# Attention, then two MLPs: a head's products with v moved into later steps of the next head

**Profiler page.** The page is one execution under the profiler, slowest core; times in us unless marked ns, Lnnn a source line. Parts: engine busy times, 40 slices in busy tenths (PEclk is TensorE's granted clock), DMA queues, the critical chain, the costliest instruction groups (busy, mean ns, idle before and its releaser), DMA issues.

```text
span 829.3 us, 14809 instructions
## 1 busy us (share of the span) xinstructions
PE 797.5 (96%) x4652; PEld 733.5 (88%) x4652; DVE 535.4 (65%) x1224; ACT 372.5 (45%) x853; POOL 290.4 (35%) x304
## 2 busy tenths in 40 slices
PE   6898999999899999999999999999999999999998
PEld 4777878787799999999999999999998888888886
DVE  6788888888879853443443344344446888888872
ACT  6788888888811211111111111111115566666643
POOL 5888889899765310010010002000455311111100
PEclk9999999999999999999999999999999999999999
DMA  6756656565354210010010021000130333333341
GB/s 174 172 136 169 160 163 175 151 164 146 104 165 143 72 29 1 1 39 1 1 39 1 1 37 28 0 1 1 39 140 29 124 115 136 137 127 134 127 140 51
DMA packets 63852, 74.06 MB, mean 89 GB/s; under 512 B 25856, under 2 KB 46976, under 8 KB 63808
## 3 DMA queue, kind: packets, MB, share of 16 engines
q1 hardware_dynamic: 63808, 73.48, 30.9%
HBM read 59.61 MB, written 13.84 MB: 89 GB/s over the span
## 4 chain that ended last, share of the span: by engine, by line
PE 88%; DVE 4%; issue 3%; POOL 2%; DMA 1%; SPq 1%; ACT 1%; DVEq 1%; POOLq 0%
PE bank L1144 23%; PE bank L1200 16%; PE bank L1241 11%; PE bank L1263 8%; PE bank L1204 8%; PE bank L1126 7%; PE bank L1103 5%; PE bank L1266 4%; PE bank L1090 3%; PE bank L1086 3%; DVE ptl L882 2%; PE bank L1089 1%; POOL w2outl L635 1%; DMA dec<-cum_scratch 1%; DMA ident<-in_ident_in 0%
## 5 line engine op out<-in xcount | busy, mean ns | idle before, releaser
L731 ACT ACTIVATE slope_h<-bank 128x384 f32<-128x384 f32 x96 | 47.2, 492 | 316.7 <-PE bank L1144 276.8
L966 DVE TENSOR_TENSOR g<-bank,slope_h 128x384 f32<-128x384 f32 x96 | 53.4, 556 | 188.5 <-ACT slope_h L731 188.5
L1200 PE MATMUL bank<-gh,wouth 128*128 128x384 f32 x384 | 128.5, 335 | 0.4 <-DVE xT L978 0.3
L1144 PE MATMUL bank<-xh,winh 128*128 128x384 f32 x384 | 128.5, 335 | 0.0
L1200 PE MATMUL bank<-gh,woutl 128*128 128x384 f32 x384 | 128.3, 334 | 0.0
L1144 PE MATMUL bank<-xl,winh 128*128 128x384 f32 x384 | 128.3, 334 | 0.0
L1144 PE MATMUL bank<-xh,winl 128*128 128x384 f32 x384 | 128.3, 334 | 0.0
L673 ACT ACTIVATE sc<-sc,negmax 128x128 f32<-128x128 f32 (+4 forms) x160 | 95.8, 599 | 18.1 <-DVE negmax L876 18.0
L882 DVE TENSOR_TENSOR ptl<-bank,pth 128x128 fp32r<-128x128 f32 (+4 forms) x160 | 78.0, 488 | 29.5 <-ACT pth L682 28.8
L564 POOL TENSOR_TENSOR xT<-xT,xl 128x384 f32<-128x384 f32 x20 | 21.7, 1114 | 209.4 <-DMA xl<-rinv_scratch 209.4
L876 DVE CUSTOM_DVE_ANT_0 sc<-bank,dec 128x128 f32<-128x128 f32 (+4 forms) x160 | 85.6, 535 | 6.2 <-PE bank L1090 3.4
(11 more groups left out here) (111 smaller groups left out, 1709.1 us busy)
## 6 DMA issues: line engine op xcount, KB each, us to landing
qk_raw<-in_qkT SPq DMA_DIRECT2D x64, 288.0 KB, 4.1
dec<-cum_scratch SPq DMA_DIRECT2D x31, 288.0 KB, 3.5
y_scratch<-yq SPq DMA_DIRECT2D x17, 512.0 KB, 2.6
yT<-y_scratch SPq DMA_DIRECT2D x68, 128.0 KB, 2.6
win_raw<-in_w_in SPq DMA_DIRECT2D x24, 256.0 KB, 2.9
wout_raw<-in_w_out SPq DMA_DIRECT2D x18, 256.0 KB, 2.6
out_x<-o_t SPq DMA_DIRECT2D x18, 256.0 KB, 2.9
v_raw<-in_v SPq DMA_DIRECT2D x32, 128.0 KB, 3.0
```

Of the source, the lines that this page charges most:

```text
L1144: last = mm(o, w[:, n, k, :], x[:, k, :], start=(m == 0), stop=(m == len(passes) - 1))
L1200: mm(bank[:, 4 + k, 0:CH], w[:, n, P * k:P * k + P], gh[n % 2][:], start=(n == 0 and w is wouth), stop=False)
```

**Old kernel.**

- median of three runs: 831.84 us
- profiled execution's own time: 831.16 us
- its span: 829.3 us
- TensorE busy: 797.5 us, 96% of the span
- VectorE busy: 535.4 us, 65%
- ScalarE busy: 372.5 us, 45%
- GpSimd busy: 290.4 us, 35%
- granted TensorE clock: full speed in the whole span

**Reference program.**

```python
# attention: 4 batches x 8 heads = 32 heads, 576 tokens, head_dim 64
scores = (1.0 / np.sqrt(D)) * np.matmul(q, k.transpose(0, 1, 3, 2))
cum = np.cumsum(np.log(np.clip(f, 0.0001, 1.0)), axis=-1)
decay = cum[:, :, :, None] - cum[:, :, None, :]
scores = np.where(causal, -1000000000.0, scores + decay)   # causal: above the diagonal
scores = scores - np.max(scores, axis=-1, keepdims=True)
attn = np.exp(scores)
attn = attn / (np.sum(attn, axis=-1, keepdims=True) + 1e-09)
attn_out = np.matmul(attn, v)
# first MLP (2304 tokens, 512 -> 2048 -> 512), second MLP (512 -> 1024 -> 512)
h = x @ w_in;  x = np.maximum(0.01 * h, h) @ w_out
h = x @ w_in2; e = np.exp(h - h_max); solu = h * e / (e.sum() + 1e-09)
out = (layernorm(solu) * g_ln) @ w_out2
```

**Change tried.** Every product with v of a head is made in the next head, ahead of the turns: the early half in its step 2 (k % QB == 1), the late half in its steps 4 and 5. The read-outs and combines move with them, and after the last pair the early half of the last head and one more combine are done outside the loop.

```diff
@@ ScalarE, pair()
-                    if k == 0 and not first:
+                    if k == 1 and not first:
                         copy_low(hp - 1, 1, 0)
-                    if k == 3 and not first:
+                    if k == 4 and not first:
                         copy_low(hp - 1, 1, 1)
-                    if k == 5:
+                    if k == QB + 1:
                         copy_low(hp, 0, 0)
-                    if k == 8:
+                    if k == QB + 4:
                         copy_low(hp, 0, 1)
@@ VectorE, pair()
                     if k == 1 and not first:
+                        combine(hp - 1, 0, 1)
+                    if k == 2 and not first:
                         combine(hp - 1, 1, 0)
-                    if k == 4 and not first:
+                    if k == QB + 1 and not first:
                         combine(hp - 1, 1, 1)
-                    if k == 6:
+                    if k == QB + 2:
                         combine(hp, 0, 0)
-                    if k == 9:
-                        combine(hp, 0, 1)
                     lower(hp, k)
@@ VectorE, after the last pair
+            combine(PAIRS - 1, 0, 1)
             combine(PAIRS - 1, 1, 0)
             combine(PAIRS - 1, 1, 1)
@@ TensorE
-            LATE_HALF = ((), (0, 1, 2), (3, 4), (), ())
-            EARLY_HALF = ((), (), (), (0, 1), ())
+            EARLY_KEYS = -(-PV_COLS[0][1] // P)
+            EARLY_STEP = 1
+            LATE_HALF = ((), (), (), (0, 1, 2), (3, 4))
...
+            def early_half(hp, k, first):
+
+                if k % QB == EARLY_STEP:
+                    for j in range(EARLY_KEYS):
+                        if k >= QB:
+                            weigh(hp, 0, 0, j)
+                        elif not first:
+                            weigh(hp - 1, 1, 0, j)
+
             def pair(hp, first, last):
...
-                    if k % QB in (1, 2):
-                        late_half(hp, k, first)
+                    early_half(hp, k, first)
+                    late_half(hp, k, first)
                     turn(hp, k, first)
-                    for j in EARLY_HALF[k % QB]:
-                        weigh(hp, k // QB, 0, j)
...
             pair(PAIRS - 1, False, True)
+            for j in range(EARLY_KEYS):
+                weigh(PAIRS - 1, 1, 0, j)
             hidden(0, 0, 1, True)
```

**Effect.** Change in run time: -0.46%.

The changed kernel takes 828.48 us, the median of 15 runs (827.04 to 832.13 us); the kernel before takes 831.95 us in 15 runs (830.41 to 836.51 us). The ratio is 0.9954, with a 95% interval from 0.9938 to 0.997.

The account below looks back on a forecast made before the run. TensorE was taken to nearly set the pace, held by one wait, with GpSimd limiting later pairs. Gains of 7 + 2 + 0 + 1 = 10 us, less 0.5, gave 822.3 us, range 817.5 to 828.5 us.

Parts of the forecast that it names:

- The removed wait: TensorE's wait in each head's second step for the previous head's fifth-block low part: 17.3 us over 32 heads, about 1.08 per pair.
- a gain of 2 us: Pairs 8 to 11: only 0.5 us per pair can be had, 2 us in all, because GpSimd limits.
- GpSimd's floor of 12.86 us a pair: Pairs 8 to 11: GpSimd takes 13.35 us per pair with 0.49 idle, so it cannot go below 12.86 us.
- about 1 us of lead: From pair 12 on: GpSimd, with no idle, gives nothing for three pairs, apart from about 1 us its buffers allow.
- the 0.2 us per pair taken back: VectorE's second and third steps of a head get a combine each, ahead of awaited low parts; priced at 0.2 us per pair.
- the steady pair's 0.9 us: Gain booked for each of pairs 0 to 7: the wait of about 1.08 us less 0.2 us taken back.
- 7 us for pairs 0 to 7: The first eight pairs at 0.9 us each, forecast as 7 us in all.
- The last pair: End of attention: with no next-pair split on GpSimd to limit it, this pair gives about 1 us.
- later weight splits: After the last v split, which starts later: 0.5 us taken off the gain for this and the weight splits behind it.

**Why the prediction was right in direction and too large.**

**The main cause of the measured outcome.** The kernel got faster because TensorE no longer waits for the fifth block's low part before the late products with v. That wait was 17.3 us over the 32 heads, 1.08 us per pair of heads, and it is absent after the change. But a pair in steady state (pairs 2 to 7, mean) fell only from 13.36 to 12.89 us, by 0.46 us. Now TensorE runs right behind the chain through ScalarE (read-out, exponential, upper) and VectorE (first low part, combine). In the trace it waits for the low part ahead of the third block's turn (0.23 us once in two heads, with 0.3 to 0.4 us of idle weight load), and the late half starts 0.12 us or so behind the end of the combine that frees its bank. With VectorE's combines cut to 32 columns a pair took 12.46 us, with ScalarE's read-outs cut to 32 columns 12.49 us and with both 12.37 us, against 12.87 us without either. So work on these two engines holds back 0.50 us a pair, against 0.62 us of missing gain. Less of it on either engine alone is worth about 0.4 us, as both lie on one chain; which of its links counts for how much stays open. The columns cut are not a cure, as most sums are left out with them; they show that next come TensorE's own stream, at 12.49 us with short read-outs, and GpSimd, at 12.37 us with both. In the profiled executions pairs 2 to 13 gave 5.7 us, and the start and the end of attention and the MLPs lost 3.7 us of it, the start by a lower TensorE clock above all.

**What was right.** The forecast was faster, and the ratio is 0.9954 (0.9938 to 0.997). The removed wait was named and it is gone. For pairs 8 to 11 a gain of 2 us was forecast, with GpSimd's floor of 12.86 us a pair, and 1.97 us was measured. That is in part luck: these pairs ran at the same 12.87 us as those before them, in which GpSimd has less to do, so this kernel does not show GpSimd setting their pace. That its floor lies near there is shown with combines and read-outs both cut: its q splits then come 12.37 us a pair up to pair 7 and 12.8 us a pair in pairs 8 to 11. For pairs 12 to 14 the forecast allowed about 1 us of lead in its text and put 0 into its sum. Measured were 0.98 us in pairs 12 and 13 and a loss of 0.17 us in pair 14: GpSimd's splits already took 13.4 to 13.5 us a pair, but the blocks kept 12.87 us, out of its lead; in pair 14 TensorE waits 0.3 us for a q split.

**First step that failed: the 0.2 us per pair taken back.** The forecast saw that TensorE's first steps of a head become light while VectorE's get a combine each, and priced that at 0.2 us. Measured are 1.08 - 0.46 = 0.62 us, which over pairs 2 to 7 makes 2.78 us where 0.9 us a pair had been booked. The price had been set without following one block around the engines. Busy times of 11.44 and 11.78 of 13.40 us on VectorE and ScalarE left little room for work that comes in clumps.

**Second step that failed: the steady pair's 0.9 us booked for pairs 0 and 1 too.** The forecast gave 7 us for pairs 0 to 7. Pairs 2 to 7 gave 2.78 us, and pairs 0 and 1, instead of about 1.8 us gained, lost 1.76 us in the profiled executions. One reason is that pair 0 does not have the wait that the change removes, because TensorE is held by GpSimd's split of the second head's q, and in pair 1 the kernel before waits for something else, the decay rows:

```profile
37.05 0.29 DVE L876 CUSTOM_DVE_ANT_0 sc<-bank,dec 128x128 f32<-128x128 f32 x1 [2.66 <-DMA dec<-cum_scratch]
```

With the decay rows loaded earlier, pair 1 took 13.36 us in the kernel before and 12.99 us in the changed one, so there it gains like the others. The products with v used to run directly behind the scores that wait for the second head's split; the new order leaves a longer pause ahead of these scores, 1.49 instead of 0.84 us at 19 us.

The other reason is the clock. After that pause the granted clock of TensorE fell from 1.00 to 0.50, from 2.4 to 1.2 GHz, until 27 us. The window of 20 to 28 us of the kernel after, and then of the changed kernel with VectorE's reciprocal of the sums moved into the next pair, which does the same work in the same order up to here:

```profile
20.00:28.00 8.00, 7.46 (x35) 6.92 (x35) 2.92 (x14) 3.81 (x12) 5.91 (x7) 0.57 0.63 136
```

```profile
20.00:28.00 8.00, 7.37 (x58) 6.64 (x58) 5.63 (x21) 6.38 (x19) 6.99 (x9) 1.00 0.52 131
```

Before the change this window shows 7.40 us of busy TensorE for 55 matmuls at 1.00. The Trainium skill, "TensorE: Matmul & The Clock Gate", Part 1, says that a hardware block sets this clock by how busy the engine has been recently. The trace agrees as far as the order of events goes, a longer pause and then the lower level; the second window shows that the level does not fall each time. The two windows also tell the clock from the order. The low part of the second head's fourth block, in the kernel before, in the one after, and in the one with the reciprocal moved, whose pause at 19 us was 1.63 us at full clock:

```profile
24.56 0.69 DVE L882 TENSOR_TENSOR ptl<-bank,pth 128x512 fp32r<-128x512 f32 x1
```

```profile
27.97 0.69 DVE L882 TENSOR_TENSOR ptl<-bank,pth 128x512 fp32r<-128x512 f32 x1 [2.20 <-ACT pth L682]
```

```profile
25.00 0.69 DVE L882 TENSOR_TENSOR ptl<-bank,pth 128x512 fp32r<-128x512 f32 x1 [0.29 <-ACT pth L682]
```

So of the 3.41 us by which the changed kernel is behind at this point, the new order accounts for 0.44 us and the low clock for about 3 us. By the end of pair 1 only 1.76 us of it are left, as the kernel before then waits 2.66 us for its decay rows. The low clock is not the same in each run: of the changed kernel's 15 runs the one with a mean clock of 1.0 took 827.04 us, against a median of 828.48 us.

**Third step, sizes at the end: the last pair and the start of the first MLP.** The last pair was to give about 1 us. It lost 0.11 us, and what follows to the end of attention, where the last head's early half and one more combine now stand outside the loop, 0.50 us. The chain of waits runs there over GpSimd, whose last v split starts only 1.45 us earlier, at 217.08 us instead of 218.53 us. For later weight splits 0.5 us had been allowed, and 1.2 us was lost in the MLPs. Attention ended 3.19 us earlier and the span only 2.0 us. In front of its first product with a split wout TensorE waits 0.80 us after the change and 0.18 us before. The chain of waits after the change runs here through VectorE's splits of wout and then through a load of it for 7.25 us; before, the first of these splits took 0.96 us and not 1.57 us, and from 236.88 us on the chain ran through TensorE's matmuls. Why the split takes longer was not looked into.

```profile
230.27 1.57 DVE wouth L957
...
231.87 1.04 DVE woutl L959
232.92 7.25 DMA wout_raw<-in_w_out
```

**A theory that fell on the way.** For a time the load of the next decay rows looked like the limit of a steady pair: with the reciprocal moved behind the next pair's first low part, the kernel took 849.27 us and a pair 14.2 to 14.7 us, with that load on the chain. Loading the rows first left the pair at 12.87 us, so it was not. It helped at the start, where the seventh q split came 2.4 us earlier (in part because the clock was low for a shorter time in that execution), and it gave the fastest kernel of the study, 825.28 us.

**What to carry to other kernels.**

When a wait of the busiest engine is taken away and the other engines are at 85% of the period too, follow one block through all engines in its new order before the wait is booked as gain: here 1.08 us removed per pair became 0.46 us. To see where a gain arose, read the rows of the last work on each block, and not those of an engine that runs ahead. Price the pairs at the start and at the end from their own rows and not from the steady one. A small item such as a reciprocal can carry a whole queue behind it, so look at what the DMA queue issues after it before it is moved.

**What the runs showed of the hardware that had not been expected.**

- TensorE's granted clock fell to 0.50 for 3 to 7 us near 21 us in the profiles of five kernels with the new order of products, after pauses of TensorE of about 1.5 to 1.7 us. It stayed at 1.00 there in both profiled kernels with the old order, whose pause is about 0.84 us. But it also stayed at 1.00 in the kernel with only the reciprocal moved, whose pause is 1.63 us, and in the kernel before a pause of 2.0 us at 36.5 us, behind the awaited decay rows, left it at 1.00; so the pause is no sure trigger. Nor is the old order free of the lower level: of 17 runs of the kernel before, one shows a mean clock of 0.994 and takes 835.53 us, where the median is 831.3 us. Of the changed kernel's 15 runs one shows a mean clock of 1.0, and it is also the fastest, 827.04 us; the slowest, 832.13 us, shows 0.993.
- DMA issue on SyncE was not cheap: four stores of 2 KB each took 1.9 us of the queue's time, from 73.79 to 75.69 us, as long as half of the decay load that had to wait behind them.
- TensorE's busy time is no measure of its work: in 52 us it rose from 47.34 to 50.23 us while the pair, with the same matmuls in it, became 0.46 us shorter. That is 12.17 us busy per pair before and 12.45 us after.
